# Decay mask moved to ScalarE's DMA queue, gate weights loaded later, state product placed ahead of the value product

### Which function is being tuned?

```python
# attention: q, k, v are (2, 8, 768, 64), lam is (8,); x of the later layers is (1536, 512)
Dmask = np.where(rel >= 0, lam[:, None, None] ** rel[None, :, :], 0.0)      # rel = i - j inside a block
...
intra = np.einsum('bhic,bhjc->bhij', qb, kb) * Dmask[None]
intra = np.einsum('bhij,bhjd->bhid', intra, vb)
inter = np.einsum('bhid,bhde->bhie', qb * lam_pow[None], kv_state)
out[:, :, sl] = intra + inter
...
kv_state = lam_block[None, :, None, None] * kv_state + np.einsum('bhsd,bhse->bhde', kb_dec, vb)
...
# dense layers
h = np.maximum(x @ w_in, 0.0)
x = h * h @ w_out
...
# router and experts
logits = x @ w_gate
e_idx = np.argmax(logits, axis=1)
eom = 1.0 / (1.0 + np.exp(-(x @ w_output_gate)))
out[mask] = gate_w[mask, None] * eom[mask, e, None] * (np.maximum(x[mask] @ w1[e], 0.0) @ w2[e])
```

### Which lines change?

Four things change. The store of the mask's table and its four reads leave SyncE's program and are issued by ScalarE, the store before its first copy of the transposed k and the reads after it. SyncE issues the first twelve loads of q, k and v one behind the other, with no wait among them. The two loads of the router's weights come behind all attention loads and the first two loads of `w_in`. TensorE computes a unit's state product before its value product, so a slot's q and k are loaded again after the state product and its v after the value product.

```diff
--- before.py
+++ after.py
@@ -263,25 +263,8 @@
                     load(i, sl, a)
 
             sp.dma_start(lam_sb[:, :], lam.rearrange("(o h) -> o h", o=1).broadcast_to([P, H])).then_inc(lam_in, 16)
-            load(0, 0, 0)
-            load(0, 0, 1)
-            load(0, 0, 2)
-
-            sp.wait_ge(zrow_ok, 1)
-            sp.dma_start(skew_dram.ap(), zrow[0:SK, :, :].rearrange("p h w -> p (h w)")).then_inc(skew_out, 16)
-            load(0, 1, 0)
-            load(0, 1, 1)
-            sp.wait_ge(skew_out, 16)
-            for g in range(P // SK):
-                skewed = bass.AP(tensor=skew_dram, offset=C - 1 - g * SK, ap=[[H * TW - 1, SK], [TW, H], [1, C]])
-                sp.dma_start(dmask[g * SK:(g + 1) * SK, :, :], skewed).then_inc(mask_in, 16)
-            load(0, 1, 2)
-            load_unit(0, 2)
-            load_unit(0, 3)
-            sp.dma_start(wg[:, :, 0:E], w_gate.rearrange("(j p) e -> p j e", p=P),
-                         allow_slow_non_contiguous=True).then_inc(wg_in, 16)
-            sp.dma_start(wg[:, :, E:2 * E], w_ogate.rearrange("(j p) e -> p j e", p=P),
-                         allow_slow_non_contiguous=True).then_inc(wg_in, 16)
+            for sl in range(U * B):
+                load_unit(0, sl)
 
             sp.wait_ge(consts_ok, 1)
             sp.dma_start(rows_dram[N:N + 1, :], zero_row[0:1, :]).then_inc(init_out, 16)
@@ -289,7 +272,10 @@
                 for sl in range(U * B):
 
                     sp.wait_ge(state_mm, U * B * (i - 1) + sl + 1)
-                    load_unit(i, sl)
+                    load(i, sl, 0)
+                    load(i, sl, 1)
+                    sp.wait_ge(av_ok, U * B * (i - 1) + sl + 1)
+                    load(i, sl, 2)
 
             def load_in(kt):
                 if kt >= 2:
@@ -304,6 +290,10 @@
 
             load_in(0)
             load_in(1)
+            sp.dma_start(wg[:, :, 0:E], w_gate.rearrange("(j p) e -> p j e", p=P),
+                         allow_slow_non_contiguous=True).then_inc(wg_in, 16)
+            sp.dma_start(wg[:, :, E:2 * E], w_ogate.rearrange("(j p) e -> p j e", p=P),
+                         allow_slow_non_contiguous=True).then_inc(wg_in, 16)
             for kt in range(KT):
                 load_out(kt)
                 if kt + 2 < KT:
@@ -510,8 +500,14 @@
                     act.wait_ge(av_ok, n + 1)
                     nc.scalar.copy(x[:, i, 0, :, sl * P:(sl + 1) * P], heads(4)).then_inc(xhi_ok, 1)
 
+            act.wait_ge(zrow_ok, 1)
+            act.dma_start(skew_dram.ap(), zrow[0:SK, :, :].rearrange("p h w -> p (h w)")).then_inc(skew_out, 16)
             act.wait_ge(k_tr, 1)
             nc.scalar.copy(kT[:, 0], heads(1)).then_inc(kT_ok, 1)
+            act.wait_ge(skew_out, 16)
+            for g in range(P // SK):
+                skewed = bass.AP(tensor=skew_dram, offset=C - 1 - g * SK, ap=[[H * TW - 1, SK], [TW, H], [1, C]])
+                act.dma_start(dmask[g * SK:(g + 1) * SK, :, :], skewed).then_inc(mask_in, 16)
             attend(0, True, False)
             with act.Fori(1, NC // U - 1) as i:
                 attend(i, False, False)
@@ -1023,14 +1019,6 @@
                         fill()
 
                     pe.wait_ge(v_in[sl], 16 * (i + 1))
-                    pe.wait_ge(masked, n + 1)
-                    for g in range(PAIRS):
-                        for r in range(2):
-                            h = 2 * g + r
-                            ins = nc.tensor.matmul(bank[4][r * D:(r + 1) * D, g * C:(g + 1) * C],
-                                                   qkv[:, sl, 2, h * D:(h + 1) * D], sc[:, b, r, g, :],
-                                                   start=False, stop=(g == PAIRS - 1), skip_group_check=True)
-                    ins.then_inc(av_ok, 1)
                     if not (last and sl >= B):
                         pe.wait_ge(kdec_ok, n + 1)
                         if not (first and sl == 0):
@@ -1040,6 +1028,14 @@
                                                    kdec[:, b, 2 * g:2 * g + 2, :].rearrange("p h d -> p (h d)"),
                                                    qkv[:, sl, 2, g * P:(g + 1) * P], start=True, stop=True)
                         ins.then_inc(state_mm, 1)
+                    pe.wait_ge(masked, n + 1)
+                    for g in range(PAIRS):
+                        for r in range(2):
+                            h = 2 * g + r
+                            ins = nc.tensor.matmul(bank[4][r * D:(r + 1) * D, g * C:(g + 1) * C],
+                                                   qkv[:, sl, 2, h * D:(h + 1) * D], sc[:, b, r, g, :],
+                                                   start=False, stop=(g == PAIRS - 1), skip_group_check=True)
+                    ins.then_inc(av_ok, 1)
                     if not end:
                         unit_qk(n + 1, 1 - b, False)
 
```

### Where does the old version spend its time?

How to read it: one execution, slowest core, us unless ns; L and a number is a source line. 1 busy time by engine, 2 the same in 40 slices (tenths; PEclk the granted TensorE clock), 3 DMA queues, 4 the chain that set the end, 5 groups by cost and what they waited for, 6 DMA issues and landing times.

```text
span 587.1 us, 9398 instructions
## 1 busy us (share of the span) xinstructions
PE 550.1 (94%) x2971; PEld 456.5 (78%) x2972; DVE 264.3 (45%) x406; ACT 203.6 (35%) x314; POOL 172.6 (29%) x119
## 2 busy tenths in 40 slices
PE   6899999999999999999999974999999999489994
PEld 5788888888888878888887863788888888378883
DVE  3777764544332322233231258445245446954222
ACT  1122344434232222222222272626254638542120
POOL 2544000000000000000000074868448669966100
PEclk8799999999999999999999995999999999989999
DMA  8977343323010000050004054675517465561000
GB/s 165 195 153 151 96 127 107 102 78 90 20 71 1 0 2 1 1 214 0 0 0 143 0 185 130 189 268 184 198 62 276 146 226 196 202 239 54 7 36 2
DMA packets 68239, 63.33 MB, mean 108 GB/s; under 512 B 41231, under 2 KB 50447, under 8 KB 68178
## 3 DMA queue, kind: packets, MB, share of 16 engines
q1 hardware_dynamic: 65570, 55.36, 31.8%
q0 software_dynamic: 2640, 7.61, 3.8%
HBM read 56.40 MB, written 7.60 MB: 109 GB/s over the span
## 4 chain that ended last, share of the span: by engine, by line
PE 87%; DVE 4%; issue 3%; DMA 2%; POOL 2%; ACT 1%; DVEq 0%; SPq 0%; POOLq 0%; ACTq 0%
PE bank L995 22%; PE bank L1074 21%; PE bank L1200 14%; PE bank L1213 14%; PE bank L958 6%; DVE wexp L914 2%; PE bank L1030 2%; PE bank L1039 2%; PE bank L980 2%; PE bank L1019 2%; POOL wexp L426 1%; DMA xs<-x_rows,slot_tok 1%; DMA dmask<-decay_rows 1%; PE bank L1084 1%; DMA lam_sb<-in_lam 0%
## 5 line engine op out<-in xcount | busy, mean ns | idle before, releaser
L995 PE MATMUL bank<-x,win 128*128 (+1 forms) x576 | 139.2, 392 | 0.0
L1074 PE MATMUL bank<-wout,hsplit 128*128 128x512 f32 x576 | 137.4, 389 | 0.0
L1074 PEld LDWEIGHTS bank<-wout,hsplit 128*128 128x128 f32 x576 | 108.1, 188 | 22.5
L995 PEld LDWEIGHTS bank<-x,win 128*128 128x128 f32 x576 | 107.2, 188 | 22.5 <-issue 0.2
L1200 PE MATMUL bank<-wexp,xsT 128*128 x384 | 96.2, 400 | 9.1 <-DVE wexp L914 8.2
L426 POOL TENSOR_TENSOR wexp<-raw_e,wexp 128x1024 fp32r<-128x1024 f32 x8 | 18.9, 2388 | 282.5 <-ACT wexp L539 282.4
L443 POOL TENSOR_TENSOR wexp<-raw_e,wexp 128x1024 f32 x35 | 94.1, 2715 | 11.7 <-ACT wexp L541 10.0
L1213 PE MATMUL bank<-wexp,h2T 128*128 x384 | 95.9, 398 | 1.3 <-DVE h2T L919 1.3
L1200 PEld LDWEIGHTS bank<-wexp,xsT 128*128 128x128 f32 x384 | 72.1, 192 | 24.1 <-issue 9.7
L1213 PEld LDWEIGHTS bank<-wexp,h2T 128*128 128x128 f32 x384 | 70.0, 188 | 14.4 <-issue 1.5
L771 DVE TENSOR_TENSOR hsplit<-sq_h,hsplit 128x512 fp32r<-128x512 f32 x48 | 33.2, 692 | 83.2 <-ACT hsplit L558 83.0
(11 more groups left out here) (148 smaller groups left out, 456.0 us busy)
## 6 DMA issues: line engine op xcount, KB each, us to landing
raw_e<-in_moe_w SPq DMA_DIRECT2D x64, 512.0 KB, 4.0
raw_in<-in_moe_w_in SPq DMA_DIRECT2D x16, 256.0 KB, 3.0
raw_out<-in_moe_w_out SPq DMA_DIRECT2D x16, 256.0 KB, 2.7
qkv<-in_q SPq DMA_DIRECT2D x12, 256.0 KB, 3.3
qkv<-in_k SPq DMA_DIRECT2D x12, 256.0 KB, 4.3
qkv<-in_v SPq DMA_DIRECT2D x12, 256.0 KB, 4.6
x_rows<-y_sb SPq DMA_DIRECT2D x12, 256.0 KB, 2.2
dmask<-decay_rows SPq DMA_DIRECT2D x4, 128.0 KB, 3.5
```

What stands on the lines that cost most here:

```text
L995: last = nc.tensor.matmul(bank[kt % 2][:, :], win[:, a, j, kt * P:(kt + 1) * P], x[:, blk, c, j, :], start=(j == 0 and (a, c) == THREE[0]) ...
L1074: last = nc.tensor.matmul(bank[4 + r][:, :], hsplit[:, kt % 2, a, r * P:(r + 1) * P], wout[:, c, kt, :], start=(kt == 0 and (a, c) == THRE ...
```

### How fast was the old version?

| | |
|---|---|
| timed executions | 588.39, 588.93, 589.44 us; median 588.93 us |
| span of the profiled execution | 587.1 us |
| TensorE matmul (PE) busy | 550.1 us, 94% |
| VectorE (DVE) busy | 264.3 us, 45% |
| ScalarE (ACT) busy | 203.6 us, 35% |
| GpSimd (POOL) busy | 172.6 us, 29% |
| chain that ended last | PE 87%, DVE 4%, issue 3%, DMA 2%, POOL 2%, ACT 1% |
| of it, waiting for dmask<-decay_rows | 1% |

### What was predicted before the run?

TensorE was taken to bound the attention from 21.7 us, with the mask's store and reads at the start setting the time. Store +0.7, reads +0.4, lighter queue less 0.2 gave +0.9 us: 589.8 us, range 587.0 to 592.6.

### What happened to the run time?

The edit cost 0.60% of the run time.

| | before | changed |
|---|---|---|
| timed executions | 588.39 to 590.43 us, median 589.44 (5) | 591.85 to 592.96 us, median 592.76 (5) |
| ratio, 95% interval | | 1.0060 [1.0044, 1.0077] |
| span of the profiled execution | 587.1 us | 591.0 us |
| mask landed | 14.86 us | 18.00 us |
| first product behind the mask | 16.32 us | 19.44 us |

By the ratio the changed kernel is slower by 3.5 us. Of the 3.9 us between the two profiled spans, 2.7 us are there when the dense layers start. The other 1.2 us come later, in the router and the experts, since in the dense layers TensorE is busy for all of 82 to 340 us in both. From the first dense product to the end the traces of this document's kernels take 513.0 to 516.3 us, in no clear order by what was changed in them, so this later part is scatter as far as the runs show, and its cause is open.

A forecast was written before the change was run, and what follows sets the result against it.

The forecast's parts named there:

- A shift of the mask's landing moves the end one for one: Start of the attention: everything behind the mask begins with the value product at 16.32 us, so its landing shifts the end equally.
- The store costs 0.5 to 1 us more: Mask table's store, 2.74 us before: sharing the transfer engines with SyncE's backlog of loads costs 0.5 to 1 us.
- The reads take 6.2 us instead of 5.8: Mask's reads: 512 KB plus 256 KB of loads take 4.2 us, plus about 2 us latency; +0.4 us.
- The 512 KB of mask took 2.86 us more, some 183 GB/s: Kernel before: reads stood behind the second unit's k, landed at 12.0 us; the mask then took 2.86 us.
- Less 0.2 us for the lighter queue later: SyncE's queue after the start: its lighter load takes 0.2 us off the forecast sum.
- The rival that I had named: Mask transfers: ScalarE's queue gets over half the engines, mask near 13 us, time about 587.0 us; faster by over 0.2%: 0.26.
- I add nothing for the clock: TensorE's wait before the mask: more idling, but the low clock (0.56) held to 21.7 us already; 0 added.
- I price the swap at 0: State product before value product: TensorE's sum stays, the output's split comes 1.1 us later, VectorE has time free; 0.
- The gate weights: 0: Later load of the router's gate weights: tens of microseconds of slack, so 0.

### Why was the prediction wrong: right place and sign, wrong size?

The forecast was 589.8 us, in 587.0 to 592.6; measured were 592.76 us, a ratio of 1.0060 [1.0044, 1.0077], 3.5 us slower. The main cause is that the attention's decay mask landed at 18.00 us instead of 14.86 us, because its reads shared the transfer engines with q, k and v loads that no unit needed yet. A unit is one batch and 128 positions of the attention.

- **"A shift of the mask's landing moves the end one for one."** Right, as far as the attention goes. The first product behind the mask moved by 3.12 us (16.32 to 19.44). Two kernels with the changed product order, both with TensorE kept busy by throwaway products while it waited, show it best: with the changed transfers the mask landed at 18.37 us and the dense layers started at 73.60 us, with those of before at 14.52 and 69.74 us. Their ratios are 1.0019 and 0.9956: the late mask is worth 3.7 us.
- **"The store costs 0.5 to 1 us more."** Right: it took 3.65 us instead of 2.74, 0.91 us. It also started 0.17 us later, as the table of powers was ready at 6.46 us instead of 6.29; that start is at 6.45 to 6.47 us in most runs, with the mask on either queue, so it isn't the change's doing.
- **"The reads take 6.2 us instead of 5.8."** This step failed. They took 7.9 us (10.12 to 18.00). The sum had 256 KB of loads beside the 512 KB of the mask, 4.2 us for both, and 2 us of latency. From 12 to 17 us the loads moved 0.48 MB beside the mask's 0.52, so its packets took 5 us; before, 967 of its 1024 packets took 2.6 us. Ahead of that 1.9 us passed in which the loads went on and 6 of the reads' 1088 packets moved, and the landing came 1 us behind it. Over the whole wait SyncE's queue moved 1.12 MB, more than four loads of 256 KB, where the sum had one. Of the 3.14 us that the landing shifted, 0.17 are the start, 0.91 the store and 2.07 the reads, where I had 0.4.
- **"The 512 KB of mask took 2.86 us more, some 183 GB/s."** This reading of the kernel before was wrong, though its rate was near the truth by luck. It let the mask move only when the second unit's k had landed, at 12.0 us. By then 609 of the mask's 1024 packets had moved, and the last of them were through by 14 us, ahead of the landing at 14.86 us. Both kernels moved about 0.2 MB a microsecond, loads and mask together.
- **"Less 0.2 us for the lighter queue later."** No run shows it: with the transfers alone changed, a full unit kept its 5.12 us.
- **Which part does it.** With the transfers changed and the product order left, the ratio was 1.0079 [1.0057, 1.0102]. With the mask on ScalarE's queue but six loads up front instead of twelve it was 0.9986 [0.9968, 1.0003], and the mask landed at 14.34 us. So moving the mask to another queue costs nothing by itself, and gains nothing that shows; the backlog of twelve loads does the harm. The rival that I had named, that ScalarE's queue gets more than half of the engines and the mask lands near 13 us, never came about: the earliest landing of any run was 14.1 us.
- **"I add nothing for the clock."** Wrong, though the size is uncertain. TensorE idled from about 13.4 to 19.4 us, its granted clock was 0.50 from 16 to 24 us, and products of 1.0 to 1.1 us took 1.9 to 2.05. Keeping TensorE busy through the wait took the changed kernel from 1.0060 to 1.0019, 2.4 us. The kernel before pays 1.8 us on average (0.9969 with such a fill). Only the difference, 0.6 us, is the change's, and the intervals of these ratios are too wide to tell it from nothing.
- **"I price the swap at 0."** Wrong by 0.8 us, in the change's favour. With the clock held, putting the state product first took the kernel before from 0.9969 to 0.9956 and the start of the dense layers from 70.71 to 69.74 us; without the fill the same swap gave 0.8 and 1.1 us in two other pairs of kernels. None of these differences is clear of its interval alone. A full unit fell from 5.12 to 4.93 us, because the state product takes 0.89 us behind the state-times-q product and 1.09 us behind the value product. At the end of the attention 0.57 us of this is given back in one wait for VectorE's mask.
- **"The gate weights: 0."** Right: 1.0001 [0.9987, 1.0015] alone.

The three terms, 3.7 for the late mask, 0.6 for the clock, less 0.8 for the product order, give 3.5 us. They are made of the same four ratios and add up to the measured one whatever the runs had given, so the sum is no check. A check that is independent of the times is the landing itself. In six kernels with the mask's transfers as before it came at 14.33 to 14.86 us, in four with ScalarE's queue and twelve loads up front at 18.00 to 18.62 us; the means are 3.8 us apart, which fits the 3.7. The 3.14 us between the two profiles compared above is at the low end.

What stays open: with nine loads up front the mask landed at 17.53 us, nearer to twelve (18.0) than to six (14.34). The loads still moving fit this, but a cost of a full queue on top isn't excluded. Nor does any run show why the reads' first packets came late while the other queue had a backlog. And 1.2 of the 3.9 us between the two profiled spans arose behind the dense layers' start, where single traces scatter by 3.3 us.

### What carries over to other kernels?

A transfer on which everything waits is not helped by a queue of its own while another queue is full: issue only the loads that are needed before it, and let the rest wait for its landing. Held back in this way, the mask on its own queue landed at 14.3 us and the time was that of before (ratios 1.0004 and 0.9986), so the rule avoids a loss and gave no gain here. Bytes to count beside such a transfer are all that are still to move when it is issued, and not one load. When a wait on the critical path grows, count also what TensorE's clock does behind it; a few throwaway products through the wait were worth more here (0.31%) than the one part of the change that helps (0.13%). Price a reorder of products by how long each takes behind its new neighbour, not by its own mean.

### What did the runs show of the hardware?

- Two queues with work shared the transfer engines nearly evenly in bytes over 5 us (0.52 and 0.48 MB), though the pieces were of 512 and 256 bytes. Within them the share went from 0.07 against 0.13 MB (12 to 13 us) to 0.15 against 0.07 MB (15 to 16 us). The sum stayed at about 0.2 MB a microsecond.
- Reads issued from 10.12 us on into an otherwise empty queue moved 6 packets before 12 us while the other queue had a backlog. With the other queue's backlog gone (six loads up front) 324 packets moved from 11 to 12 us.
- The same state product took 0.89 us behind 128-column products and 1.09 us behind 64-column ones.
- The executions of one kernel spanned 5 us (585.7 to 590.9 us, 29 executions). With one wait filled by throwaway products they spanned 2 us (585.4 to 587.4 us, 12 executions), so the clock behind that wait made a good part of the spread.
- After a fill of 2.84 us and 5.41 us of idling the clock was down again when work came (2.04 us for the state product); a fill through the whole wait kept it up (1.13 us).
